# Slot products in column groups, the first gather in the routing, the first feed-forward rows loaded by the experts, and matmuls of constants in TensorE's waits

**Profile.** One profiled execution on the slowest core, in us unless ns is written; L12 is line 12 of the kernel. 1 busy time (PEld: TensorE's weight loads), 2 busy tenths in 40 slices (PEclk: granted clock), 3 DMA queues, 4 the chain that ended last, 5 costly groups with the idle time before them and its releaser, 6 DMA issues. The chain is left out here.

```text
span 957.1 us, 14876 instructions
## 1 busy us (share of the span) xinstructions
PE 878.5 (92%) x5714; PEld 808.2 (84%) x5715; DVE 520.8 (54%) x787; ACT 460.1 (48%) x705; POOL 155.0 (16%) x177
## 2 busy tenths in 40 slices
PE   6587999999997469999999499999999999999998
PEld 5277889889897267788777399999999999999998
DVE  3667988898663722222222165555555555555553
ACT  6566776776533011111210255655555555555554
POOL 3224424453320012222222000000000000000000
PEclk9688999999997679999999699999999999999999
DMA  4321354312314414655541100100000100000000
GB/s 173 108 76 46 91 164 121 97 57 54 122 43 171 209 51 156 233 208 209 198 165 41 58 17 9 42 10 34 18 34 17 34 17 34 14 29 1 9 17 25
DMA packets 25947, 76.81 MB, mean 80 GB/s; under 512 B 3464, under 2 KB 16064, under 8 KB 23840
## 3 DMA queue, kind: packets, MB, share of 16 engines
q1 hardware_dynamic: 23712, 69.32, 20.8%
q0 software_dynamic: 2176, 6.69, 2.2%
HBM read 63.32 MB, written 12.59 MB: 79 GB/s over the span
## 5 line engine op out<-in xcount | busy, mean ns | idle before, releaser
L1492 PE MATMUL ps_ffn<-w_ffn_hi,g_hi 128*128 128x384 f32 x384 | 131.1, 342 | 1.3 <-DVE g_lo L1474 1.3
L1492 PE MATMUL ps_ffn<-x_hi,w_ffn_hi 128*128 128x384 f32 x384 | 129.6, 337 | 2.5 <-DVE tb L1466 1.3
L1493 PE MATMUL ps_ffn<-x_lo,w_ffn_hi 128*128 128x384 f32 x384 | 129.3, 337 | 0.0
L1494 PE MATMUL ps_ffn<-w_ffn_hi,g_lo 128*128 128x384 f32 x384 | 129.3, 337 | 0.0
L1493 PE MATMUL ps_ffn<-w_ffn_lo,g_hi 128*128 128x384 f32 x384 | 129.1, 336 | 0.0
L1494 PE MATMUL ps_ffn<-x_hi,w_ffn_lo 128*128 128x384 f32 x384 | 129.0, 336 | 0.0
L1466 DVE SCALAR_TENSOR_TENSOR tb<-tb,ps_ffn 128x384 f32<-128x384 f32 x128 | 65.2, 550 | 112.5 <-ACT tb L1417 112.5
L1413 ACT ACTIVATE tb<-tb 128x768 f32<-128x768 f32 x64 | 54.2, 846 | 89.9 <-DVE tb L1460 89.9
L1317 PEld LDWEIGHTS ps_moe<-xT,w_expert 128*128 128x128 f32 x768 | 90.2, 196 | 6.5 <-issue 2.5
L1474 DVE TENSOR_TENSOR g_lo<-tb,g_hi 128x768 fp32r<-128x768 f32 x64 | 61.4, 959 | 58.4 <-ACT g_hi L1424 58.4
L1317 PE MATMUL ps_moe<-xT,w_expert 128*128 128x128 f32 x768 | 90.4, 279 | 2.1 <-issue 2.1
(11 more groups left out here) (191 smaller groups left out, 1562.4 us busy)
## 6 DMA issues: line engine op xcount, KB each, us to landing
w_expert<-w_in SPq DMA_DIRECT2D x16, 1536.0 KB, 9.6
qk<-qk_in SPq DMA_DIRECT2D x24, 384.0 KB, 3.3
v<-v_in SPq DMA_DIRECT2D x24, 192.0 KB, 3.3
x_all<-x_sb SPq DMA_DIRECT2D x4, 1152.0 KB, 5.2
xg<-x_all SPq DMA_DIRECT2D x24, 192.0 KB, 2.3
out<-ob SPq DMA_DIRECT2D x24, 192.0 KB, 1.9
re<-a_re_in SPq DMA_DIRECT2D x7, 576.0 KB, 4.4
im<-a_im_in SPq DMA_DIRECT2D x7, 576.0 KB, 4.3
```

The source lines that it names most:

```text
L1492: pe.matmul(out_ap, l_hi, r_hi, start=start, stop=False)
L1493: pe.matmul(out_ap, l_hi, r_lo, start=False, stop=False)
L1494: return pe.matmul(out_ap, l_lo, r_hi, start=False, stop=stop)
```

**Starting point.**

| | before |
|---|---|
| time, median of 3 (lowest to highest) | 958.17 us (957.84 to 959.48) |
| profiled execution, its time / its span | 958.88 / 957.1 us |
| busy: PE, PEld, DVE, ACT, POOL | 878.5, 808.2, 520.8, 460.1, 155.0 us |
| last attention store to first routing transpose | 296.71 to 301.60 us |
| routing's last transpose (L1074) | 340.94 to 341.22 us |
| experts' last w2 product (L1327) ends | 525.73 us |
| last scatter's issue on GpSimd (L1248) | 527.37 to 528.37 us |
| first feed-forward row load issued (L1378) | 533.64 us |
| granted TensorE clock, 321 to 331 us / 341 to 346 / 346 to 350 | 0.50 / 0.79 / 0.50 |
| granted TensorE clock, 360 to 500 us / 530 to 540 / 540 to 546 | 1.00 / 0.50 / 0.56 |

**Computes.**

```python
def _moe_ref(x, w_skip, w_gate, w1, w2):          # x 3072 x 384, w1 8 x 384 x 1024, w2 8 x 1024 x 384
    do_compute = x @ w_skip > 0
    out = x.copy()
    xc = x[do_compute]
    logits = xc @ w_gate
    e_idx = np.argmax(logits, axis=1)
    ...
    gate_w = probs[np.arange(len(xc)), e_idx]
    for e in range(E):
        mask = e_idx == e
        h = np.maximum(xc[mask] @ w1[e], 0.0)
        y[mask] = gate_w[mask, None] * (h @ w2[e])
    out[do_compute] = xc + y
    return out

def _moe2_ref(x, w_in, w_out):                    # w_in 384 x 2048, w_out 2048 x 384
    h = x @ w_in
    sp = np.where(h > 20.0, h, np.log1p(np.exp(np.minimum(h, 20.0))))
    return (h * np.tanh(sp)) @ w_out
```

**Modification.** The slot products, one 68-column product per row group, become two products of 32 columns each (row numbers and gates), placed in four column groups of the array with even and odd row groups apart; a reduction on VectorE adds the two halves after the transpose. Tile lists are made for 32 tiles instead of 34, the last two entries being constants. GpSimd issues the first gather inside the routing block as soon as the row ids are there. SyncE loads the first three row groups of the feed-forward at the end of the experts' block, after the last scatter has landed. The first three transposes of the feed-forward go to three different PSUM banks, without waiting for each other. TensorE's expert loop (4 passes over a pair) is written out 8 times, and its loop bounds are read ahead of the first transpose. `keep_busy` multiplies constants into an unused PSUM bank in several waits of TensorE.

```diff
@@ -904,6 +903,10 @@
         self.ffn_in = [ctx.enter_context(nc.semaphore(f"w_ffn_in{n}")) for n in range(2)]
         self.piece = 2 * size // E_N
         self.expert_in = [ctx.enter_context(nc.semaphore(f"w_expert_in{n}")) for n in range(2)]
+        self.xg = ctx.enter_context(nc.sbuf_tensor("xg", [P, DM], F32))
+        self.xg_in = ctx.enter_context(nc.semaphore("xg_in"))
+        self.rows = ctx.enter_context(nc.sbuf_tensor("xg2", [P, FG, DM], F32))
+        self.rows_in = [ctx.enter_context(nc.semaphore(f"x2_in{tt}")) for tt in range(FG)]
     def ffn_buffers(self, nc, ctx):
@@ -942,7 +945,8 @@
     wr = sb("wr", [P, KD, CG])
     xT = sb("xT_r", [P, KD, GR, JT * P])
     lgT = sb("lgT", [P, JT * P])
-    slots_T = sb("slots_T", [2 * TL, P])[:]
+    slots_T = sb("slots_T", [GR * CG, P])[:]
+    slots = sb("slots", [P, 2 * MAX_TILES])
     lg = sb("lg", [P, NT, NE1])
     top = sb("top", [P, NT, 1])
     work = sb("work", [P, 3, NT * E_N])
...
@@ -986,7 +990,8 @@
     in_tile_ok = sem("in_tile_ok"); slot_ok = sem("slot_ok")
     by_slot = sem("by_slot"); slots_copied = sem("slots_copied")
     strict_ok = sem("strict_ok"); lg_ok = sem("lg_ok")
-    zero_ok = sem("zero_ok"); padded = sem("padded")
+    zero_ok = sem("zero_ok"); padded = sem("padded"); tiles_begun = sem("tiles_begun"); placed = sem("placed")
+    first_ids = sem("first_ids"); ids_padded = sem("ids_padded")
     strict = causal
     with nc.Block() as block:
@@ -1010,11 +1015,19 @@
             pool.iota(iota_e[:], pattern=[[0, NT], [1, E_N]], base=0, channel_multiplier=0).then_inc(iotas, 1)
             pool.iota(iota_c[:], pattern=[[1, NE1], [0, NT]], base=0, channel_multiplier=0).then_inc(iotas, 1)
             pool.iota(iota_s[:], pattern=[[0, 1], [1, P]], base=0, channel_multiplier=0).then_inc(iotas, 1)
-            pool.iota(iota_l[:], pattern=[[0, 1], [1, TL]], base=0, channel_multiplier=0).then_inc(iotas, 1)
+            pool.iota(iota_l[:], pattern=[[0, 1], [1, MAX_TILES]], base=0, channel_multiplier=0).then_inc(iotas, 1)
             pool.iota(number[:], pattern=[[P, NT]], base=1, channel_multiplier=1).then_inc(iotas, 1)
             pool.affine_select(out=strict[:], in_=causal[:], compare_op=ALU.not_equal, fill=0.0, base=0,
                                pattern=[[-1, P]], channel_multiplier=1).then_inc(strict_ok, 1)
+            for r, row in enumerate((ZERO_ROW, SINK_ROW)):
+                pool.memset(tile_ids[r][:, MAX_TILES:TL], row)
+            pool.memset(tile_gates[:, MAX_TILES:TL], 0.0).then_inc(ids_padded, 1)
+            pool.wait_ge(x_saved, B * 16)
+            pool.wait_ge(padded, 16)
+            pool.wait_ge(first_ids, 1)
+            pool.indirect_dma_start(out=loads.xg[:], out_offset=None, in_=x_all,
+                                    in_offset=bass.IndirectOffsetOnAxis(ap=tile_ids[0][:, 0:1], axis=0)).then_inc(loads.xg_in, 16)
         @block.scalar
         def _(act):
@@ -1035,6 +1048,11 @@
                 for kk in range(KD):
                     mm = pe.transpose(psX[t % GR][:, kk], x_sb[:, t, kk * P:(kk + 1) * P], ident[:])
                 mm.then_inc(turned, 1)
+            def keep_busy(times):
+                for _ in range(times):
+                    pe.matmul(ps[:, 3, 0:P], ident[:], ident[:], start=True, stop=True)
             def logits(bank, cols):
@@ -1064,14 +1082,23 @@
             pe.matmul(ps[:, 4, 0:NE1 * NT], strict[:], flat, start=True, stop=True)
             pe.matmul(ps[:, 5, 0:NE1 * NT], ones[:], flat, start=True, stop=True).then_inc(counts, 1)
+            keep_busy(6)
+            pe.wait_ge(tiles_begun, 1)
+            keep_busy(6)
+            pe.wait_ge(placed, 1)
+            keep_busy(6)
             pe.wait_ge(in_tile_ok, 2)
             for j in range(NT):
                 if j % (NT // SLOT_PARTS) == 0:
                     pe.wait_ge(slot_ok, j // (NT // SLOT_PARTS) + 1)
-                mm = pe.matmul(ps[0:2 * TL, 7, 0:P], in_tile[:, j], in_slot[:, j], start=(j == 0), stop=(j == NT - 1))
+                for r in range(2):
+                    g = j % 2 * 2 + r
+                    mm = pe.matmul(ps[g * CG:(g + 1) * CG, 7, 0:P], in_tile[:, j, r * MAX_TILES:(r + 1) * MAX_TILES],
+                                   in_slot[:, j], start=(j < 2), stop=(j >= NT - 2))
             mm.then_inc(by_slot, 1)
             pe.wait_ge(slots_copied, 1)
-            pe.transpose(ps[:, 6, 0:2 * TL], slots_T, ident[0:2 * TL, 0:2 * TL]).then_inc(by_tile, 1)
+            pe.transpose(ps[:, 6, 0:GR * CG], slots_T, ident[:]).then_inc(by_tile, 1)
+            keep_busy(6)
         @block.vector
         def _(dve):
@@ -1131,7 +1158,7 @@
             link(dve.tensor_scalar(ntile[:], ntile[:], 1.0, None, ALU.max))
             dve.memset(first[:, 0:1], 0.0)
             link(dve.tensor_tensor_scan(first[:, 1:E_N + 1], allone[:, 0:E_N], ntile[:], 0.0, ALU.mult, ALU.add))
-            dve.tensor_copy(first_i[:], first[0:1])
+            dve.tensor_copy(first_i[:], first[0:1]).then_inc(tiles_begun, 1)
             link(dve.scalar_tensor_tensor(off[:, 0:E_N, 0], first[:, 0:E_N], float(P), base[:, 0:E_N, 0],
                                           ALU.mult, ALU.subtract))
@@ -1141,12 +1168,13 @@
             link(dve.tensor_reduce(slot[:, :, 0], pos[:].rearrange("p e t -> p t e"), AX.X, ALU.add))
             link(dve.tensor_scalar(slot_tile[:], slot[:], 1.0 / P, -(P / 2 - 0.5) / P, ALU.mult, ALU.add))
             link(dve.tensor_scalar(slot_tile[:], slot_tile[:], MAGIC, MAGIC, ALU.add, ALU.subtract))
-            link(dve.scalar_tensor_tensor(slot[:], slot_tile[:], -float(P), slot[:], ALU.mult, ALU.add))
+            dve.scalar_tensor_tensor(slot[:], slot_tile[:], -float(P), slot[:], ALU.mult, ALU.add).then_inc(placed, 1)
+            dve.wait_ge(placed, 1)
             dve.wait_ge(x_saved, B * 16)
-            link(dve.tensor_tensor(hot_tile, iota_l[:].broadcast_to([P, NT, TL]),
-                                   slot_tile[:].broadcast_to([P, NT, TL]), ALU.is_equal))
+            by_tiles = [P, NT, MAX_TILES]
+            link(dve.tensor_tensor(hot_tile, iota_l[:].broadcast_to(by_tiles), slot_tile[:].broadcast_to(by_tiles), ALU.is_equal))
             for r, x in enumerate((number_f, gw)):
-                dve.tensor_tensor(in_tile[:, :, r * TL:(r + 1) * TL], hot_tile, x[:].broadcast_to([P, NT, TL]), ALU.mult)\
+                dve.tensor_tensor(in_tile[:, :, r * MAX_TILES:(r + 1) * MAX_TILES], hot_tile, x[:].broadcast_to(by_tiles), ALU.mult)\
                    .then_inc(in_tile_ok, 1)
             for m in range(SLOT_PARTS):
                 part = slice(m * NT // SLOT_PARTS, (m + 1) * NT // SLOT_PARTS)
@@ -1155,13 +1183,18 @@
                                   ALU.is_equal).then_inc(slot_ok, 1)
             dve.wait_ge(by_slot, 1)
-            dve.tensor_copy(slots_T, ps[0:2 * TL, 7, 0:P]).then_inc(slots_copied, 1)
+            dve.tensor_copy(slots_T, ps[:, 7, 0:P]).then_inc(slots_copied, 1)
             dve.wait_ge(by_tile, 1)
+            link(dve.tensor_reduce(slots[:], ps[:, 6, 0:GR * CG].rearrange("p (g c) -> p c g", g=2), AX.X, ALU.add))
+            numbers = slots[:, 0:MAX_TILES]
             for r, row in enumerate((ZERO_ROW, SINK_ROW)):
-                dve.tensor_scalar(empty[:, r], ps[:, 6, 0:TL], 0.0, float(row + 1), ALU.is_equal, ALU.mult)
-            link(dve.tensor_copy(tile_gates[:], ps[:, 6, TL:2 * TL]))
-            for r in range(2):
-                dve.scalar_tensor_tensor(tile_ids[r][:], ps[:, 6, 0:TL], 1.0, empty[:, r], ALU.subtract, ALU.add)
+                empty_row = dve.tensor_scalar(empty[:, r], numbers, 0.0, float(row + 1), ALU.is_equal, ALU.mult)
+                link(empty_row)
+                op = dve.scalar_tensor_tensor(tile_ids[r][:, 0:MAX_TILES], numbers, 1.0, empty[:, r], ALU.subtract, ALU.add)
+                if r == 0:
+                    op.then_inc(first_ids, 1)
+            dve.tensor_copy(tile_gates[:, 0:MAX_TILES], slots[:, MAX_TILES:2 * MAX_TILES])
+            dve.wait_ge(ids_padded, 1)
 def load_expert(sp, loads, e, par):
@@ -1176,6 +1209,13 @@
     sp.dma_start(loads.stage[m % 2], loads.part(loads.ffn_src, m)).then_inc(loads.ffn_in[m % 2], 16)
+def load_rows(sp, loads, x_all, i):
+    for tt in range(FG):
+        n = i * FG + tt
+        sp.dma_start(loads.rows[:, tt:tt + 1], tokens(x_all)[:, n:n + 1]).then_inc(loads.rows_in[tt], 16)
 def experts(nc, ctx, loads, x_all, tile_ids, tile_gates, first_i, ident):
     def sb(name, shape, dt=F32):
@@ -1185,7 +1225,7 @@
         return ctx.enter_context(nc.semaphore(name))
     (w1s, w2s) = zip(*loads.expert)
-    xg = sb("xg", [P, DM])
+    xg, xg_in = loads.xg, loads.xg_in
     xn = sb("xn", [P, DM])
     xk = sb("xk", [P, DM])
     gate = sb("gate", [P, 1])
...
@@ -1217,6 +1257,10 @@
                 sp.wait_ge(y_sum, done)
                 sp.sem_inc(ticks["sp"])
                 load_expert(sp, loads, e + 2, e % 2)
+            n = tiles(sp, E_N)
+            sp.wait_ge(stored, n * 16)
```

(94 more changed lines are left out.)

**Estimate beforehand.** TensorE was taken to bound experts and feed-forward, waiting at the two joints for chains of small steps on the path to the end. 958.2 us less 8 (routing to experts) less 6 (feed-forward) gave 944.2, range 940 to 950.

**Effect.** The edit hardly moved the run time (-0.42%).

The changed kernel takes 954.47 us (median of 8 runs, 952.83 to 956.25) against 958.38 us before (8 runs, 957.26 to 960.18): a ratio of 0.9958, 95% interval 0.9945 to 0.9971, so 3.9 us or 0.4% faster. The forecast was 944.2 us.

A forecast was written before the change was run, and what follows sets the result against it.

The forecast's parts named there:

- the joint between routing and experts: From the routing's last transpose to the second tile: early gather, held clock and loop bounds read ahead save 4.9 us.
- the slot products: Routing: 96 records in column groups take about 3.5 us instead of 7.25, ending sooner; 3 us counted.
- the start of the feed-forward: After the experts: early loads and splits not waiting for each other start the first product 5 us sooner; 6 with clock.
- The terms for the routing and the first tile: Savings from the slot products through the experts' first tile, counted together as 8 us.
- the smaller one-hot matrices: Routing: smaller one-hot matrices save 0.2 us.
- the early gather: Routing's last transpose to gathered rows, 5.7 us: without barrier and id copy, but with a reduction, 1.2 us less.
- The clock in the first tile: Experts' first tile: clock held by constants gives back 0.4 us at the first transposes, 2.1 at the first w1 products.
- loop bounds read ahead: Experts' start: reading loop bounds ahead removes about 1.2 of the 2.1 us of issue.
- a clock held by constants: Feed-forward start: at full clock the first nine products save 1 us more.
- The rival that would have made it slower: Expert code costs 14.7 us, column groups without overlap 11 more: 970 us; chance of slower by over 0.2% 0.03.

**Why the forecast was wrong.**

The forecast was 944.2 us, 14 less than before; 954.47 was measured, 3.9 less, outside the range of 940 to 950. The direction was right. The trace puts the miss at the joint between routing and experts: it grew by 5.27 us where 4.9 were to be saved, which is 10.2 of the 10.3 us missing; what the slot products gave more (0.9) and the start of the feed-forward less (1.2) nearly cancel. (The terms for the routing and the first tile add up to 8.1 us and were counted as 8.)

**The slot products: right, a little low.** The forecast gave 3.2 us to the products in column groups and the smaller one-hot matrices. Measured: 4.10 us. The 96 records took 3.26 us at a granted clock of 1.00, between the 3.0 that the rate of the logits' products gives as it stands (24 records of twice the columns in 1.50 us) and the 3.5 that was counted. With the constants ahead of them removed they took 4.90 us, and 2.46 of the 4.10 us stayed. The Trainium skill, TensorEngine Tiling (Array Packing), When to Use Tiling, names fourfold column tiling for a left operand with a free dimension of 32; the trace agrees that such groups overlap, as 96 records at 34 ns each stand against 115 ns for full-width ones in the experts.

**The step that failed: the joint from routing to experts.** The forecast took 1.2 us off for a gather issued early, between the slot transpose and the experts' first transposes; these took 4.61 us more (10.57 instead of 5.96). It priced the early gather as a shorter chain without a barrier in it, and the 8 products of constants as free. Two things were left out. First, the barrier stayed in the path, and the gather issued inside the routing block delays it: with the gather moved back, the experts' block was entered 0.8 us after VectorE's last routing instruction, with it 4.2 us after. The rows landed about 5.3 us after the slot transpose began (issued 2.0 us after it, 3.3 to land), but the block was entered after 5.7 us and TensorE's first instruction in it came after 7.0. Second, TensorE runs its instructions in order, so constants placed ahead of the transposes delay them when the rows are already there. By the late entry the clock had fallen to 0.50, and their 16 records took 3.78 us.

That is the main cause of the small gain: the early gather opens the next block late, and the constants then stand in the path. Undoing either gives back 3.4 to 4.0 of the 10.3 us missing, and undoing both no more. With the 8 products alone removed the kernel took 950.47 us, 4.0 less, and 4.79 less in the trace from the slot transpose to the second tile. With the gather alone moved back it took 951.05 us; with both, 950.81. The forecast's 1.2 us for the early gather were not there in any of them. Even without the constants 6.3 us to the forecast stay missing, most of it in the same joint: the first transposes came 7.25 us after the slot transpose where 4.8 were forecast, and the stretch from there to the second tile took 15.14 us, its w1 products at 8.20, where 12.3 were forecast.

**The clock in the first tile: it came, and was worth nothing.** The forecast gave 2.1 us for the first w1 products at 2.4 GHz, 0.4 for the transposes and 1.2 for loop bounds read ahead. The w1 products did fall from 7.62 to 5.62 us, and the time from the start of the transposes to the first product from 3.00 to 1.44 us. But the second tile's gather starts only once the first tile's rows are copied away, and its rows reached TensorE at 357.83 us, 7.8 us after that copy's end at 350.03. In the kernel before, the w1 products, at 1.2 GHz for their first 4 us, covered this. At 2.4 GHz TensorE waited 2.31 us, the clock fell, and the w2 products took 7.02 instead of 5.33 us. The stretch from the first transposes to the second tile grew by 0.66 us where 3.7 fewer were forecast. In the kernel without constants ahead of the slot products the clock rose later (one trace, so perhaps by chance), the w1 products took 7.49 us, and that same stretch was 2.21 us shorter. The Trainium skill, TensorE: Matmul & The Clock Gate, Part 1, says that the throttled state is the default and activity lifts it; the trace agrees, with 0.50 after the idle time ahead of the constants and 1.00 from near 349 us, when they had run. But a lifted clock shortens the end only where nothing else was about to be waited for.

**The start of the feed-forward: right, except for the clock.** The forecast moved the first product 5 us ahead and gave 1 us more for a clock held by constants. The first gave 5.44 us: rows loaded ahead of the block's end and three transposes in three PSUM banks. The second gave nothing: the transposes ran at 2.4 GHz, then TensorE waited 1.91 us behind ScalarE's table load and the split, and the first 12 products ran at 1.2 GHz, where 8 had before; the rest of the kernel grew by 0.62 us. Without those constants the time from the last w2 product to the first product of the feed-forward was 11.20 instead of 11.19 us.

**The rival that would have made it slower** (code for seven more expert bodies, 14.7 us; column groups that do not overlap) did not happen: from the second tile to the end of the experts both kernels take 162.88 us, and the 96 records in column groups took 3.26 us, not 14.5.

In sum, by the traces: 4.10 and 4.82 us saved at the slot products and at the feed-forward, 5.27 lost between the slot transpose and the second tile, where 4.9 were to be saved.

**What to carry to other kernels.**

An instruction that fills a wait is free only while the wait lasts: before adding work in order ahead of something critical, work out when its input lands after the rest of the change, and at which clock the filler will run. A DMA moved ahead of a block's end may hold that end open; compare the entry of the next block, not the issue of the DMA. And before counting a faster engine's gain, follow its next wait: in the first tile 2.0 us of faster products became 2.3 us of waiting and a lower clock behind it.

**What the runs showed of the hardware.**

- An indirect DMA in flight on GpSimd at the end of a block: in four kernels the next block began 3.6 to 3.7 us after its instruction started and 2.4 to 2.6 us after it ended; in the two with the gather moved back, 0.8 us after the last VectorE instruction. What takes the time is open: this DMA landed 3.3 us after its issue, but at the end of the experts' block the next block began 3.3 us after the last scatter was known to have landed.
- Loads that SyncE issued at the end of the experts' block did not delay its end: the next block was entered 6.2 us after the last scatter's start with them (529.59 to 535.78) and 6.3 without (527.37 to 533.65).
- The clock's rise is not tied to one place in the code. The same 48 records of the first w1 products took 5.62, 7.49, 7.62, 8.20 and 8.45 us in different kernels, as the rise fell before or in them; in one profile the clock even held through the idle time ahead of the two counting products (0.60 instead of 1.06 us for the first), and the stretch from the one-hot of experts to the slot transpose was 14.78 instead of 15.60 us.
- Column groups of 32: 96 float32 records of 128 columns in 3.26 us, 34 ns each, against 0.27 us for one record's own duration in the profile.
